# Channel mixer, first product: the 64-row products of neighbouring tiles on opposite halves of the array's rows

**Profile.** The page is one execution under the profiler, slowest core; times in us unless marked ns, Lnnn a source line. Parts: engine busy times, 40 slices in busy tenths (PEclk is TensorE's granted clock), DMA queues, the critical chain, the costliest instruction groups (busy, mean ns, idle before and its releaser), DMA issues.

```text
span 354.3 us, 8185 instructions
## 1 busy us (share of the span) xinstructions
PE 331.7 (94%) x3384; PEld 317.6 (90%) x3384; DVE 176.2 (50%) x354; ACT 131.6 (37%) x245; POOL 146.4 (41%) x176
## 2 busy tenths in 40 slices
PE   1879969899999999999999999989989999999996
PEld 1769758799999999999999999978889998899996
DVE  8974656765542334233422442049963248953332
ACT  6321445645532123113320334138941027941110
POOL 8831685979680041005000105614963133832230
PEclk9965587999999999999999999999999999999999
DMA  6998287911432002000200000400000100010002
GB/s 199 265 275 299 77 239 219 256 40 58 148 119 62 2 0 89 0 0 0 89 0 0 0 2 7 158 0 0 3 1 2 56 0 2 0 56 2 0 20 93
DMA packets 12147, 25.12 MB, mean 71 GB/s; under 512 B 1304, under 2 KB 7192, under 8 KB 12120
## 3 DMA queue, kind: packets, MB, share of 16 engines
q1 hardware_dynamic: 12120, 24.75, 23.0%
HBM read 22.78 MB, written 1.97 MB: 70 GB/s over the span
## 4 chain that ended last, share of the span: by engine, by line
PE 72%; ACT 5%; DVE 3%; POOL 1%; issue 1%; POOLq 0%; ACTq 0%
PE expo L1140 15%; PE score L1140 11%; PE head L1140 6%; PE head L1390 4%; PE head L1391 4%; PE head L1392 4%; PE gain L1140 2%; PE gain L1345 2%; PE expo L1442 2%; PE expo L1441 2%; PE expo L1440 2%; PE score L1390 2%; PE score L1392 2%; PE score L1391 2%; PE gain L1440 2%; PE gain L1442 2%
## 5 line engine op out<-in xcount | busy, mean ns | idle before, releaser
L634 POOL COPY X<-x2c 128x960 f32<-128x960 f32 x4 | 4.0, 988 | 82.5 <-DVE x2c L1053 82.5
L1140 PE MATMUL expo<-uh,ch1h 128*128 128x384 f32 x96 | 32.7, 340 | 0.0
L797 ACT ACTIVATE hidh<-expo 128x384 fp32r<-128x384 f32 x32 | 15.8, 492 | 44.1 <-PE expo L1140 44.1
L1140 PE MATMUL expo<-ul,ch1h 128*128 128x384 f32 x96 | 32.1, 334 | 0.0
L1023 DVE SCALAR_TENSOR_TENSOR hidl<-expo,hidh 128x384 fp32r<-128x384 f32 x32 | 17.8, 558 | 26.5 <-ACT hidh L797 26.5
L1390 PE MATMUL head<-ch2h,hidh 128*128 128x320 f32 x96 | 30.2, 314 | 0.0
L1392 PE MATMUL head<-ch2h,hidl 128*128 128x320 f32 x96 | 29.7, 309 | 0.0
L1391 PE MATMUL head<-ch2l,hidh 128*128 128x320 f32 x96 | 29.6, 309 | 0.0
L661 POOL TENSOR_TENSOR gtl<-tmp,gth 128x384 fp32r<-128x384 f32 x14 | 14.6, 1046 | 30.4 <-ACT gth L864 30.4
L864 ACT ACTIVATE gth<-tmp 128x384 fp32r<-128x384 f32 x14 | 7.3, 525 | 39.1 <-DVE tmp L1103 39.1
L1140 PE MATMUL expo<-uh,ch1l 128*128 128x384 f32 x64 | 21.4, 334 | 0.0
(11 more groups left out here) (309 smaller groups left out, 1058.0 us busy)
## 6 DMA issues: line engine op xcount, KB each, us to landing
stage<-w_sgT_dram SPq DMA_DIRECT2D x3, 768.0 KB, 4.4
kr<-kn_dram SPq DMA_DIRECT2D x6, 320.0 KB, 3.9
vr<-vn_dram SPq DMA_DIRECT2D x6, 320.0 KB, 4.5
X<-on_dram SPq DMA_DIRECT2D x6, 320.0 KB, 5.8
kt<-kT_dram SPq DMA_DIRECT2D x12, 160.0 KB
qt<-qT_dram SPq DMA_DIRECT2D x12, 160.0 KB
qc<-qT_dram SPq DMA_DIRECT2D x12, 160.0 KB
stage<-w_ch_dram SPq DMA_DIRECT2D x3, 640.0 KB, 4.3
```

What stands on the lines that cost most here:

```text
L797: act.activation(hidh[:, f, :], WIDE[wide_n(0, f) % 3][:, 0:CK], ACT.Relu).then_inc(hi_ready, 1)
L1140: ins = pe.matmul(bank, a, x, start=(n == 0), stop=(n == len(terms) - 1))
```

**Timings so far.**

- median of 3 runs: 358.91 us (353.3 to 359.2)
- profiled execution: 356.11 us, span 354.3 us
- mean granted TensorE clock: 0.957 of full speed
- TensorE busy, matmuls: 331.7 us, 94% of the span
- TensorE busy, weight loads: 317.6 us, 90%
- DVE / ACT / GpSimd busy: 176.2 / 131.6 / 146.4 us

**Task.**

```python
    xt = x.transpose(0, 2, 1)
    h = np.maximum(xt @ w_tok1, 0.0) @ w_tok2
    u = x + h.transpose(0, 2, 1)
    h2 = np.maximum(u @ w_ch1, 0.0) @ w_ch2      # w_ch1: 320 x 1536, w_ch2: 1536 x 320
    return (u + h2).astype(np.float32)
```

**Patch.** The low part of the third block of `w_ch1` is put in the upper 64 rows for the even tiles of 128 columns, as before, and in the lower 64 rows for the odd ones. The eighth product of a tile then reads only the 64 rows that hold the high part. Tiles are taken in a new order (`COLS_OF`), ten of the twelve in pairs: the first tile of a pair ends with its 64-row product, and the second begins with its own, which lies on the other 64 rows and goes to another bank.

```diff
+    PAIRS = ((0, 1), (3, 4), (5, 6), (7, 8), (9, 10))
+    COLS_OF = [0, 1, 10, 2, 3, 4, 5, 6, 7, 8, 9, 11]
...
+            if u == U_CH1 - 1:
+                tiles = lambda ap, odd: ap.rearrange("p (f two n) -> p f two n", two=2, n=P)[:, :, odd, :]
+                for odd, rows in enumerate((slice(R, P), slice(0, R))):
+                    low = tiles(ch1h[rows, 2, :], odd)
+                    ins = pool.tensor_tensor(low, tiles(stage[rows, u % 2, 0:n], odd), f32(low), ALU.subtract)
+                    if odd == 0:
+                        ins.then_inc(low_even, 1)
+                        pool.wait_ge(low_even, 1)
+                ins.then_inc(split, 1)
+                units_split(pool, u + 1)
+                return
...
+        def hidden_bank(f):
+            return WIDE[wide_n(0, f) % 3][:, 0:CK]
+
+        def hidden_cols(f):
+            return slice(COLS_OF[f] * P, (COLS_OF[f] + 1) * P)
+
+        def hidden_whole(f, first, last):
+            terms = channel_terms(ch1h, ch1l, uh, ul, hidden_cols(f), slice(0, CK))[0:7]
+            for n, (a, x) in enumerate(terms):
+                ins = pe.matmul(hidden_bank(f), a, x, start=(first and n == 0), stop=(last and n == len(terms) - 1))
+            return ins
+
+        def hidden_half(f, start):
+            rows = slice(R, P) if COLS_OF[f] % 2 else slice(0, R)
+            return pe.matmul(hidden_bank(f), ch1h[rows, 2, hidden_cols(f)], ul[rows, 2, :], start=start, stop=not start)
+
         def hidden(i, f):
             pe.wait_ge(wide_taken, wide_n(i, f) + 1)
-            three(WIDE[wide_n(0, f) % 3][:, 0:CK], channel_terms(ch1h, ch1l, uh, ul, slice(f * P, (f + 1) * P),
-                                                                 slice(0, CK))).then_inc(wide_ready, 1)
+            hidden_whole(f, True, False)
+            hidden_half(f, False).then_inc(wide_ready, 1)
+
+        def hidden_pair(i, f):
+
+            pe.wait_ge(wide_taken, wide_n(i, f) + 1)
+            hidden_whole(f, True, False)
+            pe.wait_ge(wide_taken, wide_n(i, f + 1) + 1)
+            hidden_half(f, False).then_inc(wide_ready, 1)
+            hidden_half(f + 1, True)
+            hidden_whole(f + 1, False, True).then_inc(wide_ready, 1)
+
+        def hiddens(i, fs):
+            for f in fs:
+                if any(f == a for a, _ in PAIRS):
+                    hidden_pair(i, f)
+                elif not any(f == z for _, z in PAIRS):
+                    hidden(i, f)
```

More of the change, by code:

```diff
@@ L255, in build @@
     ch1_loaded = [sem(f"ch1_loaded{k}") for k in range(2)]
+    low_even = sem("low_even")
     ch1_hi = sem("ch1_hi")
@@ L1372, in _ @@
         pe.wait_ge(turn_taken, 2 + KT)
+        def hidden_bank(f):
[10 more added lines that the diff above has]
+            return pe.matmul(hidden_bank(f), ch1h[rows, 2, hidden_cols(f)], ul[rows, 2, :], start=start, stop=not start)
         def hidden(i, f):
             pe.wait_ge(wide_taken, wide_n(i, f) + 1)
-            three(WIDE[wide_n(0, f) % 3][:, 0:CK], channel_terms(ch1h, ch1l, uh, ul, slice(f * P, (f + 1) * P),
-                                                                 slice(0, CK))).then_inc(wide_ready, 1)
+            hidden_whole(f, True, False)
[13 more added lines that the diff above has]
+                    hidden(i, f)
         def channel_chunk(i, more):
-            for f in range(AHEAD, NF):
-                hidden(i, f)
+            hiddens(i, range(AHEAD, NF))
             units_split(pe, U_CH2)
@@ L1389, in channel_chunk @@
                         pe.wait_ge(wide_taken, wide_n(i, f) + 4)
-                    pe.matmul(bank, hidh[:, f, rows], ch2h[:, f, :], start=(f == 0), stop=False)
-                    pe.matmul(bank, hidh[:, f, rows], ch2l[:, f, :], start=False, stop=False)
-                    ins = pe.matmul(bank, hidl[:, f, rows], ch2h[:, f, :], start=False, stop=(f == NF - 1))
+                    pe.matmul(bank, hidh[:, f, rows], ch2h[:, COLS_OF[f], :], start=(f == 0), stop=False)
+                    pe.matmul(bank, hidh[:, f, rows], ch2l[:, COLS_OF[f], :], start=False, stop=False)
+                    ins = pe.matmul(bank, hidl[:, f, rows], ch2h[:, COLS_OF[f], :], start=False, stop=(f == NF - 1))
                 ins.then_inc(tokb_ready, 1)
@@ L1398, in channel_chunk @@
                 pe.wait_ge(turn_taken, turn_n(i, KT - 1) + 3)
-                for f in range(2):
-                    hidden(i + 1, f)
+                hiddens(i + 1, range(2))
                 pe.wait_ge(tokb_taken, tokb_n(i, TPC - 1) + 4)
                 turn(i, KT, x2c, (0, 1))
-                hidden(i + 1, 2)
+                hiddens(i + 1, (2,))
                 turn(i, KT, x2c, (2,))
-        for f in range(AHEAD):
-            hidden(0, f)
+        hiddens(0, range(AHEAD))
         with pe.Fori(0, NCK - 1) as i:
```

**Outcome.** Change in run time: +1.8%.

The changed kernel takes 364.39 us (median of 4 runs, 360.69 to 366.99) beside 358.25 us for the kernel before (4 runs, 353.3 to 359.2). The ratio is 1.018, 95% interval 1.011 to 1.025, and it counts only the fast runs of each kernel, those within 1.5% of its fastest. So the changed kernel is slower, by about 1.8%, where a gain of 0.7% was forecast; whether it is slower by more than 2% stays unclear. The profiled execution took 362.25 us, with a span of 360.4 us.

What follows compares the result with a forecast made beforehand. TensorE was taken to bound the channel mixer. Pairs save 3.5 us, less a quarter for second loads and layout changes, leaving 2.6 us; from about 357 us this gives 354.3 us, range 350.3 to 358.3.

Steps and rivals of the forecast that it cites:

- TensorE bounds the channel part: Channel mixer: TensorE sets the pace; ACT's ReLU waits 44.1 us for matmuls, which wait for nothing.
- a product is worth its slot of 0.173 us and not its listed 0.33 us: Channel mixer's 384-column products: pipelined, starting 0.17 to 0.18 us apart, so one taken away is worth 0.17 us.
- two halves on opposite rows run together: Paired 64-row eighth products: each pair saves one slot, 5 pairs x 4 chunks x 0.173 us = 3.5 us.
- the changes of layout and the second weight load take a quarter of the gain: At each pair: these may not hide wholly, so a quarter comes off the gain, leaving 2.6 us, about 0.7%.
- the two unpaired tiles of a chunk neither gain nor lose: Lone 64-row eighth products in the channel mixer: no effect on time, neither gain nor loss.
- GpSimd's two instructions stay hidden: Third weight block's low part: the single instruction took 3.52 us, some 6 us before its first reader, so splitting is hidden.
- The way to the other side that was named: Halves don't overlap, TensorE drains at 28 places, two changes each, 0.16 us apiece: 9 us more, 366 us; over 2% slower 0.05.

**Why the prediction was wrong.**

The forecast was a gain of 2.6 us, from about 357 to 354.3 us, with a range of 350.3 to 358.3. Measured were 364.39 us beside 358.25 us.

The main cause: TensorE loses about 0.40 us each time its products go from 128 rows to 64 and back to 128. The change put in 28 such places, 20 with a pair and 8 with a lone half. They cost 28 x 0.40 = 11.2 us, and the pairs save 20 x 0.173 = 3.5 us. The difference, 7.7 us, is what the channel part (from the channel mixer's first product to the start of the gated mixer) grew by: from 136.00 to 143.65 us. With the eighth products on all 128 rows again, and everything else of the change kept, the kernel was back at the time of before (357.15 beside 356.44 us, ratio 1.001, interval 0.995 to 1.006).

The Trainium skill says it in "TensorEngine Tiling (Array Packing)", section "Key Properties": "Changing tiling mode (not just tile) drains the TensorE". The traces agree, and give the price here: starts 0.27, 0.37 and 0.28 us apart where the distance between two whole products, the slot, is 0.173 us.

Point by point:

- That TensorE bounds the channel part, and that a product is worth its slot of 0.173 us and not its listed 0.33 us: right. The part grew by what its matmul starts grew by.
- That two halves on opposite rows run together: right, and without loss. Both start at 93.84 us, and when each pair was issued twice, the second pair added 0.18 us.
- That the changes of layout and the second weight load take a quarter of the gain, 0.9 us in all: this is the step that failed. It was a guess with no row behind it, 0.04 us a pair; measured are 0.40 us at each of 28 places, 11.2 us in all. The second load costs nothing (a pair takes as long as a lone half, 0.92 us); the changes cost it all.
- That the two unpaired tiles of a chunk neither gain nor lose: wrong, by the same step. They lose the most at each place, as they pay the change and save no slot. With these 8 products alone back on 128 rows, the channel part fell from 143.65 to 140.53 us, 3.1 us.
- That GpSimd's two instructions stay hidden: borne out. They took 3.74 us from 85.42 us on, and ended some 4 us before the first product that reads them; with them in place and the eighth products on 128 rows the time was that of before.
- The way to the other side that was named, a drain at 28 places at 0.32 us each with no overlap, 366 us: it had the mechanism and nearly the size (0.40 us). But it came with a second condition, that the halves don't overlap, which is false, and the two were weighed as one; being slower by over 2% got a chance of 0.05. Drain and overlap don't exclude each other: here the pairs overlap and the run still breaks at the change. With the overlap kept, the prediction's own figures would have given 9.0 - 3.5 = 5.5 us more, beside the 7.65 us by which the part grew.

The overlap was argued from the attention part, where 64 quarter-array products took 1.27 us. That row shows a long run of one size and says nothing of a change of size. The trace of before has such changes, 21 us later, where attention products on 64 rows and 64 columns of the array stand between 128-row ones. The timeline of the kernel before, TensorE's matmuls:

```profile
70.30 0.31 PE L1274 MATMUL expo<-xl,tokh 128*128 128x320 f32 x1
70.45 0.31 PE L1275 MATMUL expo<-xh,tokl 128*128 128x320 f32 x1
70.69 1.14 PE L1209 MATMUL gain<-St,qc 64*64 64x41 f32 x64
...
72.69 0.41 PE L1273 MATMUL expo<-xh,tokh 128*128 128x320 f32 x1
72.94 0.31 PE L1274 MATMUL expo<-xl,tokh 128*128 128x320 f32 x1
73.09 0.31 PE L1275 MATMUL expo<-xh,tokl 128*128 128x320 f32 x1
```

The slot of these is 0.147 us. Into the 64-row products it is 0.24 us, and behind the first 128-row product after them 0.25 us: 0.10 us more at each end, the same excess as in the changed kernel (0.27 and 0.28 against 0.173). Taken over to the 28 places (an estimate from these rows), these two steps alone are 0.20 us x 28 = 5.6 us, more than the 3.5 us to be won, and would have turned the forecast.

**What to carry to other kernels.**

Price a change of the array's division before pricing the overlap: look in the trace for a place where products of the two sizes meet, and read the starts on both sides. Here a visit to 64-row products costs 0.40 us and each pair in it saves 0.173 us (a second pair set behind the first added one slot, 0.18 us). So by these numbers (an estimate; longer runs of pairs were not timed for gain) three pairs or more would have to stand together before anything is won, and a lone 64-row product among 128-row ones, as here, is better left on 128 rows.

**What was not expected of the hardware.**

With 96 rows in place of 64 for the eighth product of the even tiles, such a product among 128-row ones keeps its slot (starts 0.17 to 0.18 us apart around it), while a 64-row one breaks the run by 0.40 us. The weights show how: within a run of one size a load starts a slot ahead of its matmul, and across the change it starts only with it, behind 0.25 us of idle time of the loader on the way in and 0.18 us on the way back.

Where each pair was issued twice in a row, the 0.40 us come apart into four steps of 0.27 to 0.28 us, each about 0.10 us over the slot: the change and the step behind it, on the way in and on the way back. The step behind isn't special to the change. It also stands behind a wait for a bank (0.28 us, with the eighth products on 128 rows). So about half of the 0.40 us goes to late starts at the two changes themselves, and half to the step that follows other stops of TensorE as well. Why 64 rows break the run and 96 don't is not shown.
